# The first group's substitution by halves of the batches, and GpSimd's scalings in four parts

## What was changed

For group 0 the seven stages are done first for half 0 alone, and then its outputs. The first four stages of half 1 (`SECOND`) follow on TensorE before the first dense layer; stages 4 to 6 and the outputs of half 1 are put between pieces of the dense layer of pair 0. In these stages VectorE does the copies of half 1 for both sides. The k scores of group 1 go from before the first dense layer to behind `new_state(0)`, on the path that groups 2 and later already take, with all four copies on ScalarE. The move of half 1 to `xt` is issued behind two loads. On GpSimd the large scaling in `invert` and that in `scale_v` become four instructions each, and for groups 3 and later `scale_v` is done inside `invert`, behind its step 12, and not ahead of it. The semaphore counts of group 0 follow the new order (`steps_done`, `copies_done`, `updates_done`).

```diff
+BETWEEN = 12
+SECOND = 4
...
     if g == 0:
+        for s in range(SECOND, STAGES):
+            mlp(2.6)
+            out.append(("second", 0, s))
+        mlp(2.6)
+        out.append(("secondout", 0, 0))
         mlp(100.0, NF1)
         mlp(2.7)
         out.append(("state", 0, 0))
+        out.extend(("k", 1, s) for s in range(4))
         out.extend(("q", 1, s) for s in range(4))
...
-        def invert(eng, g):
+        def invert(eng, g, between=None):
...
-            eng.tensor_tensor(g_sb, g_sb, db, ALU.mult).then_inc(inv_step, 1)
+            pieces = 1 if g == 0 else 4
+            for i in range(pieces):
+                rows_of = slice(i * BS // pieces, (i + 1) * BS // pieces)
+                ins = eng.tensor_tensor(g_sb[:, rows_of, :], g_sb[:, rows_of, :], db[:, rows_of, :], ALU.mult)
+            ins.then_inc(inv_step, 1)
...
+                if between is not None and j == BETWEEN:
+                    between(g)
...
             move_y(sp, 0, 0, XT_PARTS[:FIRST_MOVES])
-            move_y(sp, 0, 1, XT_PARTS)
             load_rows(k_sb, k_rows, 0, k_loaded)
             load_qt(1)
+            move_y(sp, 0, 1, XT_PARTS)
...
-                pool.tensor_tensor(vv, vv, nrm_rows[:, :].unsqueeze(2).broadcast_to([P, U, D]), ALU.mult).then_inc(v_scaled, 1)
+                for i in range(4):
+                    us = slice(i * U // 4, (i + 1) * U // 4)
+                    ins = pool.tensor_tensor(vv[:, us, :], vv[:, us, :], nrm_rows[:, us].unsqueeze(2).broadcast_to([P, U // 4, D]), ALU.mult)
+                ins.then_inc(v_scaled, 1)
...
-                        scale_v(g + 2)
-                        invert(pool, g + 2)
+                        invert(pool, g + 2, scale_v)
...
@@ ScalarE, group 0
-                solve(0, s)
+                solve(0, s, (0,))
...
-            for n in (1, 2):
-                act.wait_ge(k_mm, 4 + n + 1)
-                act.copy(views["mk"].rearrange("p (a x) -> p a x", a=2)[:, :, FIRST_K[n] * 512:(FIRST_K[n] + 1) * 512],
-                         first_k_banks(FIRST_K[n])).then_inc(k_copied, 1)
...
@@ VectorE, solve
-                        elif a == 0:
+                        elif a == 0 or (g == 0 and half == 1):
...
@@ VectorE, group 0
-                solve(0, s)
+                solve(0, s, (0,))
             norms(1)
-            dve.wait_ge(y_copied, 1)
-            dve.wait_ge(out_mm, 2)
-            dve.tensor_copy(yt[0:PW, RH:R, :].rearrange("p (b r) t -> p b (r t)", b=2), att[0:PW, 2:4, :]).then_inc(y_copied, 1)
-            for n in (0, 3):
-                dve.wait_ge(k_mm, 4 + n + 1)
...
+            for s in range(SECOND):
+                solve(0, s, (1,))
...
@@ TensorE, group 0
-                solve(0, s)
+                solve(0, s, (0,))
...
-            outputs(0)
-            for s in FIRST_K:
...
-                scores(first_k_banks(s), s, kts).then_inc(k_mm, 1)
+            outputs(0, (0,))
+            for s in range(SECOND):
+                solve(0, s, (1,))
             for i in range(2):
                 pe.wait_ge(win_loaded[i], 16 * KD)
...
+                    elif kind == "second":
+                        solve(0, n, (1,))
+                    elif kind == "secondout":
+                        outputs(0, (1,))
```

More of the change, by code:

```diff
@@ L73 @@
              else [(h * D, ((h + 1) * D) // P * P), (((h + 1) * D) // P * P, (h + 1) * D)])]
-FIRST_K = (0, 2, 3, 1)
 XT_DMAS = 16 * len(XT_PARTS)
@@ L349, in score_banks, with steps_done, copies_done, updates_done @@
             return (att[:, 0:2, :], att[:, 2:4, :], hp[:, 0:2, :])[step % 3]
-        def first_k_banks(s):
-            return x2p[:, 0:2, :] if s == 3 else score_banks(s)
+        def steps_done(g, s, half):
+            return half * STAGES + s + 1 if g == 0 else 2 * STAGES * g + 2 * s + half + 1
+        def copies_done(g, k, half):
+            return half * NB + k + 1 if g == 0 else 2 * NB * g + 2 * k + half + 1
+        def updates_done(g, k, half):
+            return (half * (NB - 1) + k) * 2 if g == 0 else 4 * (NB - 1) * g + 4 * (k - 1) + 2 * half + 2
         def rank_bank(i):
@@ L596, in roots, with solve @@
                 act.activation(root[:, :], g_diag, ACT.Sqrt).then_inc(rooted, 1)
-            def solve(g, s):
+            def solve(g, s, halves=(0, 1)):
                 if s % 2 == 0:
@@ L601, in solve @@
                     blk = block_rows(1, k)
-                    for half in range(2):
-                        act.wait_ge(solve_mm, 2 * STAGES * g + 2 * s + half + 1)
+                    for half in halves:
+                        act.wait_ge(solve_mm, steps_done(g, s, half))
                         act.copy(v_sb[blk, 1, half * RH:(half + 1) * RH, :].rearrange("p r d -> p (r d)"),
@@ L701, in _ @@
                         solve(gg, n)
+                    elif kind == "secondout":
+                        copy_y(0, 1)
                     elif kind == "out":
@@ L779, in ks, with solve @@
                                       ALU.subtract).then_inc(r_ready, 1)
-            def solve(g, s):
+            def solve(g, s, halves=(0, 1)):
                 k = (s + 1) // 2
-                for half in range(2):
-                    dve.wait_ge(solve_mm, 2 * STAGES * g + 2 * s + half + 1)
+                for half in halves:
+                    dve.wait_ge(solve_mm, steps_done(g, s, half))
                     for a in range(2):
@@ L790, in solve @@
                             dve.tensor_tensor(rv, rv, ps, ALU.subtract).then_inc(r_updated, 1)
-                        elif a == 0:
-                            dve.tensor_copy(v_sb[blk, 0, half * RH:(half + 1) * RH, :].rearrange("p r d -> p (r d)"),
-                                            ps).then_inc(w_copied[0], 1)
+                        elif a == 0 or (g == 0 and half == 1):
+                            dve.tensor_copy(v_sb[blk, a, half * RH:(half + 1) * RH, :].rearrange("p r d -> p (r d)"),
+                                            ps).then_inc(w_copied[a], 1)
             def mask_q(g, s):
@@ L920, in _ @@
             for s in range(STAGES):
-                solve(0, s)
+                solve(0, s, (0,))
             norms(1)
-            dve.wait_ge(y_copied, 1)
-            dve.wait_ge(out_mm, 2)
-            dve.tensor_copy(yt[0:PW, RH:R, :].rearrange("p (b r) t -> p b (r t)", b=2), att[0:PW, 2:4, :]).then_inc(y_copied, 1)
-            for n in (0, 3):
-                dve.wait_ge(k_mm, 4 + n + 1)
-                dve.tensor_copy(views["mk"].rearrange("p (a x) -> p a x", a=2)[:, :, FIRST_K[n] * 512:(FIRST_K[n] + 1) * 512],
-                                first_k_banks(FIRST_K[n])).then_inc(k_copied, 1)
+            for s in range(SECOND):
+                solve(0, s, (1,))
             for g in range(NG):
@@ L1041, in k_scores @@
             def k_scores(g, s):
-                assert g >= 2
                 if s == 0:
@@ L1056, in q_scores @@
                 if s < 3:
-                    pe.wait_ge(k_copied, 4 * g + s + 2 if g >= 2 else 4 * g + 4)
+                    pe.wait_ge(k_copied, 4 * g + s + 2)
                 else:
@@ L1060, in q_scores @@
                 if s == 1:
-                    pe.wait_ge(state_added, g)
                     scored[0] = g
@@ L1085, in solve @@
                     elif s % 2:
-                        pe.wait_ge(w_copied[0], 2 * NB * g + 2 * (k - 1) + half + 1)
-                        pe.wait_ge(w_copied[1], 2 * NB * g + 2 * (k - 1) + half + 1)
+                        pe.wait_ge(w_copied[0], copies_done(g, k - 1, half))
+                        pe.wait_ge(w_copied[1], copies_done(g, k - 1, half))
                     else:
-                        pe.wait_ge(r_updated, 4 * (NB - 1) * g + 4 * (k - 1) + 2 * half + 2)
+                        pe.wait_ge(r_updated, updates_done(g, k, half))
                     pe.sem_inc(pe_passed, 1)
@@ L1108, in solve, with outputs @@
                     ins.then_inc(solve_mm, 1)
-            def outputs(g):
+            def outputs(g, halves=(0, 1)):
                 for a in range(2):
-                    pe.wait_ge(w_copied[a], 2 * NB * (g + 1))
+                    pe.wait_ge(w_copied[a], copies_done(g, NB - 1, halves[-1]))
                 pe.wait_ge(q_masked, 4 * (g + 1))
@@ L1147, in mlp @@
                             pe.wait_ge(weights_ready, 1)
-                            pe.wait_ge(k_copied, 8)
                         else:
```

## The program it belongs to

```python
# attention: batch 4, heads 8, sequence 768, head width 48
k_n = k / (norm(k) + 1e-6)
for t in range(S):
    y[:, :, t] = einsum('bhd,bhde->bhe', q[:, :, t], state)
    v_old = einsum('bhde,bhd->bhe', state, k_n[:, :, t])
    state = state + beta[t] * einsum('bhd,bhe->bhde', k_n[:, :, t], v[:, :, t] - v_old)
# dense: 3072 tokens, 384 -> 2048 -> 384
h = x @ w_in
x = maximum(0.01 * h, h) @ w_out
# experts: 8 of 384 -> 1024 -> 384, one per token by argmax of x @ w_gate
out[mask] = gate_w * sigmoid(x @ w_output_gate) * (maximum(x[mask] @ w1[e], 0) @ w2[e])
```

## Where the time went without the edit

| what | value |
|---|---|
| median of three runs | 1058.46 us |
| the profiled execution, its own time | 1056.07 us |
| its span from first to last instruction | 1054.2 us |
| TensorE busy (matmuls) | 1010.5 us, 96% of the span |
| VectorE busy | 498.3 us, 47% |
| ScalarE busy | 190.1 us, 18% |
| GpSimd busy | 322.0 us, 31% |
| chain that ended last, by engine | PE 87%, DVE 7%, DMA 3%, issue 1%, ACT 1% |
| first four of 40 slices (26.4 us each): PE busy, in tenths | 7, 6, 8, 9 |
| the same slices: granted TensorE clock, in tenths | 8, 8, 6, 9 |
| the same slices: VectorE busy, in tenths | 6, 7, 4, 7 |

### Its profile

How to read it: one execution, slowest core, us unless ns; L and a number is a source line. 1 busy time by engine, 2 the same in 40 slices (tenths; PEclk the granted TensorE clock), 3 DMA queues, 4 the chain that set the end, 5 groups by cost and what they waited for, 6 DMA issues and landing times.

```text
span 1054.2 us, 24142 instructions
## 1 busy us (share of the span) xinstructions
PE 1010.5 (96%) x10052; PEld 889.4 (84%) x10052; DVE 498.3 (47%) x1096; ACT 190.1 (18%) x335; POOL 322.0 (31%) x436
## 2 busy tenths in 40 slices
PE   7689999999999999999999999999899999999995
PEld 6478988989989998999998999999678787878784
DVE  6747474474577639573758534535212221222221
ACT  4513021211521133121412111211000000000000
POOL 1478502850088105830287000100332110101010
PEclk8869999999999999999999999999999999999998
DMA  7803211420501150021300039204377441111110
GB/s 158 203 27 82 61 33 30 94 62 3 119 3 22 43 99 24 1 63 24 69 1 32 3 78 261 83 1 136 106 186 201 111 125 37 29 37 37 37 37 11
DMA packets 82170, 73.02 MB, mean 69 GB/s; under 512 B 43823, under 2 KB 70545, under 8 KB 82048
## 3 DMA queue, kind: packets, MB, share of 16 engines
q1 hardware_dynamic: 74512, 47.63, 20.7%
q0 software_dynamic: 7104, 23.90, 7.2%
q10 hardware_dynamic: 464, 0.20, 0.1%
HBM read 55.40 MB, written 12.09 MB: 64 GB/s over the span
## 4 chain that ended last, share of the span: by engine, by line
PE 87%; DVE 7%; DMA 3%; issue 1%; ACT 1%; SPq 0%; POOL 0%; POOLq 0%; DVEq 0%
PE x2p L1183 22%; PE hp L1153 19%; PE x2p L1308 14%; PE hp L1317 14%; PE att L1105 4%; PE att L1096 3%; PE att L1037 2%; DVE late L821 2%; PE att L1121 2%; DMA late<-in_w_out 2%; PE att L1116 2%; PE att L1071 2%; DVE late L823 2%; PE hp L1037 1%; DVE late L825 1%
## 5 line engine op out<-in xcount | busy, mean ns | idle before, releaser
L1153 PE MATMUL hp<-xt,win 128*128 128x256 f32 x1152 | 255.7, 381 | 2.4 <-issue 2.4
L1183 PE MATMUL x2p<-wb,late 128*128 128x200 f32 x1344 | 239.7, 336 | 4.4 <-DVE late L821 4.4
L1153 PEld LDWEIGHTS hp<-xt,win 128*128 128x128 f32 x1152 | 217.2, 190 | 31.1 <-issue 2.6
L1183 PEld LDWEIGHTS x2p<-wb,late 128*128 128x128 f32 x1344 | 225.9, 190 | 9.0 <-DVE late L821 5.9
L1308 PEld LDWEIGHTS x2p<-arena 128*128 128x128 f32 x1152 | 132.3, 192 | 9.0 <-DVE arena L978 2.9
L1308 PE MATMUL x2p<-arena 128*128 128x128 f32 x1152 | 132.6, 275 | 2.1 <-DVE arena L978 2.1
L1317 PE MATMUL hp<-arena 128*128 128x384 f32 x384 | 127.8, 486 | 0.0
L821 DVE SCALAR_TENSOR_TENSOR late<-late 128x512 f32<-128x512 f32 x96 | 82.0, 854 | 57.5 <-ACT late L621 57.1
L1317 PEld LDWEIGHTS hp<-arena 128*128 128x128 f32 x384 | 71.2, 190 | 44.4
L578 POOL DMA_INDIRECT out<-arena,token x28 | 27.9, 997 | 245.6 <-DVE arena L1003 245.6
L329 POOL TENSOR_TENSOR arena<-arena 128x31 f32<-128x31 f32 (+15 forms) x155 | 96.6, 623 | 12.2
(11 more groups left out here) (171 smaller groups left out, 957.9 us busy)
## 6 DMA issues: line engine op xcount, KB each, us to landing
arena<-slots SPq DMA_DIRECT2D x116, 48.0 KB, 1.8
arena<-in_qt SPq DMA_DIRECT2D x12, 384.0 KB, 6.3
arena<-in_w SPq DMA_DIRECT2D x12, 384.0 KB, 15.0
arena<-in_w SPq DMA_DIRECT2D x3, 1536.0 KB, 19.6
arena<-in_w POOLq DMA_DIRECT2D x12, 384.0 KB, 6.1
arena<-in_w POOLq DMA_DIRECT2D x3, 1536.0 KB, 12.0
xt<-arena SPq DMA_DIRECT2D x69, 48.0 KB, 2.0
late<-in_w_out SPq DMA_DIRECT2D x4, 768.0 KB, 8.7
```

The source lines that it names most:

```text
L1153: ins = pe.matmul(hp[:, m % 2, j * PAIR_T:(j + 1) * PAIR_T], win[:, k, f * P:(f + 1) * P], xt[:, (2 * g + pair) % 3, k, :], start=(k == 0) ...
L1183: ins = pe.matmul(x2p[:, (NPR * pr + i) % 2, 0:HALF_N], held, wb[:, i, m, :], start=(m == 0), stop=(m == HB - 1))
```

## Measured

Change in run time: +0.77%.

The changed kernel takes 1065.48 us (median of 7 runs, 1064.94 to 1067.54) against 1055.6 us for the kernel before (median of 7, the three of the table above among them). The ratio is 1.0077, 95% interval 1.0063 to 1.0091: slower by 0.8%, about 8.1 us, inside the forecast range and inside 1%, but clearly not the same. (The two medians stand 9.9 us apart; the text goes by the ratio, whose interval ends at 9.6 us.) The profiled execution spans 1064.6 us, before 1054.2 us.

The account below looks back on a forecast made before the run. Bound: the stretch from 44.4 to 82.5 us before the first dense layer, TensorE waiting for VectorE, partly at the lower clock. Terms -6.5 + 9 + 2 - 1.2, about +3 us, gave no change: 1059 us, range 1051 to 1066.

Parts of the forecast that it names:

- a sum of about +3 us: Around the first dense layer: -6.5 + 9 + 2 - 1.2 us, less a part of the 3.3 us gap if it falls elsewhere.
- Half 0's outputs start near 65 us: Before the first dense layer: half 0's seven stages alone let its outputs start near 65 us, not at 71.0.
- the 3.3 us gap: Between stages before the first dense layer: a 3.3 us gap that no engine causes, part of which might fall elsewhere.
- The dense layer starts near 76 us and not at 82.5 us: First dense layer: starts near 76 us, not 82.5, as half 0's outputs come sooner; gain 6 to 7 us.
- Stages 4 to 6, half of the outputs and waits: Inside the dense layer: half 1's stages 3.1 us, half the outputs about 2, TensorE's waits for VectorE's copies perhaps 2 more.
- Clearly slower, at about 1070 us: Case of half chain wholly at lower clock, dense layer from 80 us at that clock too; slower by over 1%: 0.12.
- The k scores cost 3.8 us: Moved out from ahead of the dense layer, k scores come back as 3.8 us and cover the 1.2 us state wait.
- GpSimd's four parts cost little: GpSimd's scalings in four parts: cost little, and nothing on the path that the forecast could see.

## Review

### Why the forecast of no change held, and where its sum failed

The forecast was 1059 us, no change, with a sum of about +3 us. Measured were 1065.48 us against 1055.6 us, ratio 1.0077 (about 8.1 us). The time lies in the range and within 1%, yet the kernel is slower beyond doubt, and the sum missed more than half of it. That the time lies in the range is owed to its width: its upper end, 1066 us, is half a microsecond above the measured time.

**Main cause.** Work that was moved behind the start of the first dense layer comes back there, as the forecast had it. What was gained for it ahead of the layer is 2.6 us and not 6 to 7 us, and most of that shortfall is one wait that no part of the sum had. It is about half of the 8.1 us.

Because half 0 is done sooner, VectorE begins the small norm steps of group 1 at 65.8 us and not at 72.6 us. GpSimd is then still in its last mixing of the weights (to 68.57 us) and in the clearing behind it (to 69.46 us). VectorE's first norm step, 0.18 us in the kernel before, lasts until 69.50 us, and the copies of half 1 stand behind it. With only the norm steps moved behind half 1's four stages, the layer started at 76.5 us and not at 79.9 us and the ratio fell from 1.0077 to 1.0038 (4.1 us, with intervals that leave 2.4 us either way). With GpSimd free 3.0 us earlier (one mixing left out) the layer started at 77.2 us, the ratio fell to 1.0044 (3.5 us), and the step ended again with the clearing, after 1.18 us.

The Trainium skill, "SBUF — State Buffer", section "Who interferes with whom", says that VectorE and GpSimd share one pair of ports, which the first holds for a whole instruction, and that `tensor_scalar` can need it. The trace agrees that the step is held up: this `tensor_scalar` took 3.74 us beside GpSimd and 0.18 us alone. It goes further in one point: the step waited not for one GpSimd instruction but for two in a row, 0.9 us beyond the end of the first. The same section of the Trainium skill says that a VectorE instruction with at most one SBUF input, outside such modes, does not contend; the subtractions of stage results, which read one input from PSUM, took 1.13 us for two of them in the middle of the mixing, as they do after it.

**The rest is in part argued.** In the kernel before, TensorE waits ahead of the first layer after both halves' outputs, and the k scores stood in that wait: 2.40 us of it were left idle. Moved behind the state, with nothing else changed, they cost 0.0023 of the time, about 2.4 us. Two things stand in that run's profile: the wait is empty (3.73 us idle) and the layer ran at a lower granted clock (23.69 us and not 20.96 us). The second is not the moved scores' alone: with only GpSimd's instructions changed and TensorE's work ahead of the layer as before, it took 22.52 us. For half 1's outputs a cost is likely but not settled: with both halves' stages done together ahead of the layer, putting these outputs back in front took the ratio from 1.003 to 1.0018, and the intervals overlap.

Point by point:

- *Half 0's outputs start near 65 us.* Right: 64.2 us. The estimates (6.2 us of matmuls, 5.7 us of VectorE, hops, the gap, the low clock) held as a sum. The forecast also let part of the 3.3 us gap fall away; it did not: two gaps of the same kind, 2.2 and 1.5 us, stand in the new chain.
- *The dense layer starts near 76 us and not at 82.5 us, a gain of 6 to 7 us.* This is the step that failed. It started at 79.9 us, a gain of 2.6 us. The step took the time from outputs to layer over from the kernel before (11.5 us; it became 15.7 us) and never asked what VectorE and GpSimd were doing at the new, earlier time. With the norm wait out of the way the layer started at 76.5 us.
- *Stages 4 to 6, half of the outputs and waits cost about 7 us inside the layer.* Too small: the layer lasted 9.2 us longer. The woven matmuls (5.4 us) and the 1.9 us of idle time (30.13 less 28.24) are as forecast. Most of what was left out is the clock: the layer's first twelve matmuls took 4.09 us where the next twelve took 2.86 us. The granted clock over the stretch ahead of the layer was 0.61, between the levels of 1.2 and 2.4 GHz, and 0.85 in the profile of the kernel before. Since the layer began at the lower clock in the run with only GpSimd's instructions changed too, this 1.2 us is not shown to come from the change.
- *Clearly slower, at about 1070 us, if the half chain ran wholly at the lower clock and the layer began at 80 us and at that clock too.* Half of this came true: the layer began at 79.9 us and at the lower clock. The half chain did not run wholly at it (granted clock 0.76), and the late start came for the most part from the norm wait.
- *The k scores cost 3.8 us and save the 1.2 us wait for the state.* Right: what follows the layer grew by 2.5 us.
- *GpSimd's four parts cost little.* Right. Alone they gave a ratio of 0.9984 (0.9968 to 0.9999). VectorE's two waits of 2.87 and 2.84 us in the products of a later group are gone, the first because the scaling of v now comes later, the second because beside the four parts of the inversion's scaling VectorE's operations take at most 1.21 us; what that brings (from the product of keys and state in group 2 to that in group 3 it takes 113.1 us and not 115.0 us) is mostly lost again in the stretch behind it, where the inversion, with the scaling of v now inside it, ends later (50.5 us and not 48.8 us from that product to the new state).

As the ratios add up: GpSimd's parts -1.7 us, norm wait +4.1, k scores +2.4, together +4.8 of 8.1 us. The intervals of these three together leave about 3 us either way, and the k scores were moved alone only in the kernel before, so this is a rough account. What is left, some 3 us, would belong to the woven stages and outputs and to the low clock at the start of the layer; the runs don't separate these. Whether the halves are done apart or together makes no measurable difference once the wait is gone (1.0038 with the halves apart and the norm steps moved, 1.003 with the halves together, intervals overlapping), so doing half 0 alone first has no measurable worth here.

### What to carry to other kernels

When a change lets a piece of work start earlier, look up what the other engines are doing at that new time, not only whether its inputs are there: here a 0.18 us step waited 3.6 us for an engine that it shares no data with. Work that stands in a wait which stays is nearly free; before moving it into a stretch where TensorE is full, ask what will fill the wait in its place. And before laying a lower clock to a change, look for it in a run that left that stretch alone.

### What the hardware showed that was not expected

- A VectorE instruction of 128x32 numbers, issued in the middle of a GpSimd instruction, did not slip in between that one and the next. It waited through both (65.76 to 69.50 us, with GpSimd's instructions ending at 68.57 and 69.46 us), although the second only clears memory. With one mixing fewer it was issued 0.25 us before the end of the last mixing (65.28 against 65.53 us) and again waited through the clearing: 1.18 us.
- Beside the same mixings VectorE's copies and subtractions from PSUM took their usual 0.55 us each, and its transpose from PSUM its usual 1.25 us.
- With the k scores and half 1's outputs gone, an idle stretch of 6.3 us ahead of the layer was followed by matmuls at the low clock: 54 of them took 14.11 us, where 96 took 20.96 us in the profile of the kernel before. With TensorE's work ahead of the layer as before and no such idle stretch, 96 took 22.52 us in another profile (only GpSimd's instructions changed), so the idle stretch is not shown to be the only cause.
